# A separate order of work for the last batch of a three-stage mixer kernel

## The diff under test

The loop over the middle batches keeps its order (the removed `if more` tests were always true there). For the last batch:

- ScalarE makes tap 0 and the high part of each `x2` piece in turn, and then does sigmoid and high part of the gated product piece by piece; the copies of the projection's first half come after all of these.
- VectorE mixes the residual sums, the taps of both halves and the gated products in one fixed list, so that a row block's taps end at different times.
- TensorE's second projection goes row block by row block (m outside, c inside) into three other PSUM banks, each row block with its own wait.
- The last three output chunks are stored in three transfers of 128 tokens instead of one of 384.

```diff
+        bLast = [banks[i] for i in (6, 7, 3)]
...
+            def project_last(b):
+                for m in range(KT):
+                    pe.wait_ge(gh_done, b * U + KT + m + 1)
+                    pe.wait_ge(gl_done, b * U + KT + m + 1)
+                    for c in range(CH, NC):
+                        last = three(bLast[c - CH][:, 0:C], [t[:, m, c * P:(c + 1) * P] for t in uu],
+                                     [t[:, 2, m * C:(m + 1) * C] for t in ws], m == 0, m == KT - 1)
+                        if m == KT - 1:
+                            last.then_inc(out_ps, 1)
...
-                project(b0 + B - 1, 1, False)
+                project_last(b0 + B - 1)
...
+            def last_gated(b):
...
+                sigmoid_of(0, 0)
+                sigmoid_of(0, 1)
+                high_of(0, 0)
+                high_of(0, 1)
+                sigmoid_of(0, 2)
+                high_of(0, 2)
+                for m in range(KT):
+                    sigmoid_of(1, m)
+                    high_of(1, m)
+
+            def last_batch(b):
+                copy_out(b - 1, 1)
+                for th in range(2):
+                    high_u(b, th)
+                act.wait_ge(o_out[1], b * 16)
+                for i in range(U):
+                    th, m = divmod(i, KT)
+                    act.wait_ge(x2_done, b * U + i + 1)
+                    nc.scalar.activation(half(gatec, i), x2c[:, m, th * TH:(th + 1) * TH], ACT.Copy,
+                                         scale=cw[:, m, 0:1]).then_inc(tap0, 1)
+                    nc.scalar.activation(half(xs[0], i), x2_half(i), ACT.Copy).then_inc(xh_done, 1)
+                last_gated(b)
+                copy_out(b, 0)
+                for c in range(CH, NC):
+                    act.wait_ge(out_ps, b * U + c + 1)
+                    nc.scalar.activation(out_tile(c), bLast[c - CH][:, 0:C], ACT.Copy).then_inc(o_done, 1)
...
+            def last_mix(b):
...
+                u_sums(b)
+                nc.vector.memset(x2c[:, :, 0:PAD], 0.0)
+                x2_sums(b, 0, (0,))
+                tap(0, 0, 1)
+                x2_sums(b, 0, (1,))
+                tap(0, 0, 2)
+                tap(0, 1, 1)
+                tap(0, 0, 3)
+                x2_sums(b, 0, (2,))
+                tap(0, 1, 2)
+                tap(0, 0, 4)
+                tap(0, 1, 3)
+                x2_sums(b, 1, (0,))
+                tap(0, 2, 1)
+                tap(0, 1, 4)
+                tap(0, 2, 2)
+                x2_sums(b, 1, (1,))
+                tap(1, 0, 1)
+                tap(0, 2, 3)
+                tap(1, 0, 2)
+                x2_sums(b, 1, (2,))
+                tap(0, 2, 4)
+                value(0, 0)
+                tap(1, 0, 3)
+                value(0, 1)
+                tap(1, 1, 1)
+                tap(1, 0, 4)
+                value(0, 2)
+                tap(1, 1, 2)
+                tap(1, 2, 1)
+                tap(1, 1, 3)
+                tap(1, 2, 2)
+                value(1, 0)
+                tap(1, 1, 4)
+                tap(1, 2, 3)
+                tap(1, 2, 4)
+                value(1, 1)
+                value(1, 2)
...
+            def store_last(b, b0):
+                for c in range(CH, NC):
+                    sp.wait_ge(o_done, b * U + c + 1)
+                    sp.dma_start(out[b - b0, c * P:(c + 1) * P, :], out_tile(c)
+                                 ).then_inc(o_out[1] if c == NC - 1 else o_last, 16)
```

More of the change, by code:

```diff
@@ L245, in mixer @@
         cv = sem("cv")
+        o_last = sem("o_last")
         sg_done = sem("sg_done")
@@ L328, in angle_tiles, with last_tap @@
             return chunk(im, c), gatec[:, n, 0:TH]
+        LAST_TAPS = [(th, m, n) for th, m, n in (
[3 rows of a table added]
+        def last_tap(b, th, m, n):
+            return (TAPS - 1) * b * U + LAST_TAPS.index((th, m, n)) + 1
         def out_tile(c):
@@ L1064, in copy_out, with sigmoid_of, high_of, batch @@
                     nc.scalar.activation(out_tile(c), bOut[c][:, 0:C], ACT.Copy).then_inc(o_done, 1)
+            def last_gated(b):
+                def sigmoid_of(th, m):
+                    i = th * KT + m
+                    act.wait_ge(cv, last_tap(b, th, m, TAPS - 1))
+                    nc.scalar.activation(half(gatec, i), half(gatec, i), ACT.Sigmoid).then_inc(sg_done, 1)
+                def high_of(th, m):
+                    i = th * KT + m
+                    act.wait_ge(gv_done, b * U + i + 1)
+                    nc.scalar.activation(half(uu[0], i), half(gatec, i), ACT.Copy).then_inc(gh_done, 1)
+                sigmoid_of(0, 0)
[23 more added lines that the diff above has]
+                    nc.scalar.activation(out_tile(c), bLast[c - CH][:, 0:C], ACT.Copy).then_inc(o_done, 1)
             def blocks(b0):
-                def batch(b, pending, more):
+                def batch(b, pending):
                     if pending:
@@ L1074, in batch @@
                     high_x2(b, 1)
[L1075 to L1078, removed]
+                    high_x(b + 1, 0)
+                    copy_xx(b + 1, 0)
+                    copy_xx(b + 1, 1)
                     first_tap(b, 1)
-                    if more:
-                        copy_xx(b + 1, 2)
-                        copy_xx(b + 1, 3)
+                    copy_xx(b + 1, 2)
+                    copy_xx(b + 1, 3)
                     sigmoid(b, 0)
-                    if more:
-                        copy_xx(b + 1, 4)
-                        copy_xx(b + 1, 5)
+                    copy_xx(b + 1, 4)
+                    copy_xx(b + 1, 5)
                     high_gated(b, 0)
[L1088 to L1091, removed]
+                    high_x(b + 1, 1)
+                    angle_tables()
+                    trigs(b + 1, 0)
                     copy_out(b, 0)
-                    if more:
-                        trigs(b + 1, 1)
+                    trigs(b + 1, 1)
                     sigmoid(b, 1)
@@ L1098, in blocks @@
                 if b0 > 0:
+                    act.wait_ge(o_last, 32)
                     for th in range(2):
@@ L1110, in blocks @@
                         act.wait_ge(x_st[r], B * 32)
-                batch(b0, False, True)
+                batch(b0, False)
                 with act.Fori(b0 + 1, b0 + B - 1) as b:
-                    batch(b, True, True)
-                batch(b0 + B - 1, True, False)
-                copy_out(b0 + B - 1, 1)
+                    batch(b, True)
+                last_batch(b0 + B - 1)
             steps = phase1(first, slot)
@@ L1510, in values, with mix @@
                                             ALU.mult).then_inc(gv_done, 1)
-            def mix(b, more):
+            def mix(b):
                 u_sums(b)
@@ L1519, in mix, with tap, value @@
                 conv(b, 0, range(2, TAPS))
-                if more:
-                    conv(b, 1, (1,))
+                conv(b, 1, (1,))
                 values(b, 0)
[L1523 to L1527, removed]
-                values(b, 1)
+                conv(b, 1, (2,))
+                angles_and_taps(b)
+                values(b, 1)
+            def last_mix(b):
+                def tap(th, m, n):
+                    i = th * KT + m
+                    if n == 1:
+                        dve.wait_ge(tap0, b * U + i + 1)
+                    else:
+                        dve.wait_ge(cv, last_tap(b, th, m, n - 1))
+                    nc.vector.scalar_tensor_tensor(half(gatec, i), x2c[:, m, th * TH + n:th * TH + n + TH],
+                                                   cw[:, m, n:n + 1], half(gatec, i), ALU.mult,
+                                                   ALU.add).then_inc(cv, 1)
+                def value(th, m):
+                    i = th * KT + m
+                    dve.wait_ge(val_ps, b * U + i + 1)
+                    dve.wait_ge(sg_done, b * U + i + 1)
+                    nc.vector.tensor_tensor(half(gatec, i), banks[i][:, 0:TH], half(gatec, i),
+                                            ALU.mult).then_inc(gv_done, 1)
+                u_sums(b)
[36 more added lines that the diff above has]
+                value(1, 2)
@@ L1555, in blocks @@
                                             ALU.subtract).then_inc(wsl_done, 1)
-                mix(b0, True)
+                mix(b0)
                 with dve.Fori(b0 + 1, b0 + B - 1) as b:
-                    mix(b, True)
-                mix(b0 + B - 1, False)
+                    mix(b)
+                last_mix(b0 + B - 1)
             steps = phase1(first, slot)
@@ L1885, in blocks @@
                 store(b0 + B - 2, b0, 1)
-                for th in range(2):
-                    store(b0 + B - 1, b0, th)
+                store(b0 + B - 1, b0, 0)
+                store_last(b0 + B - 1, b0)
+                sp.wait_ge(o_last, (b0 // B + 1) * 32)
                 for o in o_out:
```

## The program it belongs to

```python
def _moe_ref(x, w_theta, w_tok_r, w_tok_i, w_ch):
    theta = x @ w_theta
    cos_t, sin_t = (np.cos(theta), np.sin(theta))
    zr = x * cos_t
    zi = x * sin_t
    yr = np.einsum('ts,bsd->btd', w_tok_r, zr)
    yi = np.einsum('ts,bsd->btd', w_tok_i, zi)
    u = x + (yr + yi)
    return (u + np.maximum(u @ w_ch, 0.0))

def _moe2_ref(x, w_val, conv_w, w_out):
    B, S, D = x.shape
    K = conv_w.shape[0]                                  # 5 taps
    xp = np.concatenate([np.zeros((B, K - 1, D)), x], axis=1)
    gate_pre = np.zeros((B, S, D))
    for k in range(K):
        gate_pre += conv_w[k][None, None, :] * xp[:, k:k + S, :]
    gate = 1.0 / (1.0 + np.exp(-gate_pre))
    val = x @ w_val
    return (gate * val @ w_out)

x = attention(q, k, v, a_re, a_im)                       # stage 1, a decayed linear attention
x = _moe_ref(x, ...)                                     # stage 2, "moe"
out = _moe2_ref(x, ...)                                  # stage 3, "moe2"
```

## Where the time went without the edit

| what | value |
|---|---|
| median of 3 runs | 584.72 us (581.29 to 585.18) |
| the profiled execution's own time, and its span | 586.12 us, 584.3 us |
| busy: PE, DVE, ACT, POOL | 535.9, 397.2, 347.8, 225.3 us |
| PE busy in 546.30 to 556.00 (9.70 us) | 9.70 us, granted clock 1.00 |
| PE busy in 556.00 to 572.00 (16.00 us) | 8.48 us, granted clock 0.80 |
| PE busy in 572.00 to 584.30 (12.30 us) | 5.71 us, granted clock 0.78 |
| DVE busy in 556.00 to 572.00 | 9.00 us |

### One profiled run, no edit

How to read it: one execution, slowest core, us unless ns; L and a number is a source line. 1 busy time by engine, 2 the same in 40 slices (tenths; PEclk the granted TensorE clock), 3 DMA queues, 4 the chain that set the end, 5 groups by cost and what they waited for, 6 DMA issues and landing times.

```text
span 584.3 us, 10102 instructions
## 1 busy us (share of the span) xinstructions
PE 535.9 (92%) x3738; PEld 490.5 (84%) x3738; DVE 397.2 (68%) x598; ACT 347.8 (60%) x576; POOL 225.3 (39%) x196
## 2 busy tenths in 40 slices
PE   1798999999999999989999999999999999999955
PEld 0367777887787788879999999999899998999944
DVE  4889888887888867899218982069950399711860
ACT  7997887776878766747217761256732377612531
POOL 1172243332424152834725722365332355304430
PEclk9899999998999999989999999999999999999987
DMA  9708759272736552010020010120101201001011
GB/s 233 171 17 340 174 177 231 62 185 78 166 97 150 142 180 83 1 41 1 1 73 10 1 40 1 42 81 2 40 1 40 81 0 39 2 1 40 1 41 45
DMA packets 63193, 45.45 MB, mean 78 GB/s; under 512 B 51120, under 2 KB 58032, under 8 KB 62896
## 3 DMA queue, kind: packets, MB, share of 16 engines
q1 hardware_dynamic: 63152, 44.91, 27.0%
HBM read 35.40 MB, written 9.44 MB: 77 GB/s over the span
## 4 chain that ended last, share of the span: by engine, by line
PE 66%; DVE 16%; ACT 7%; issue 7%; POOL 2%; DMA 1%; SPq 0%; DVEq 0%; POOLq 0%; ACTq 0%
PE bank L591 12%; PE bank L592 12%; PE bank L593 12%; PE bank L360 6%; PE bank L372 6%; DVE gate L1501 5%; PE bank L400 4%; PE bank L382 4%; PE bank L405 3%; PE bank L423 2%; PE bank L437 2%; DVE wtrl L1429 2%; PE bank L440 2%; DVE gate L1451 1%; DVE x L1451 1%
## 5 line engine op out<-in xcount | busy, mean ns | idle before, releaser
L1482 DVE TENSOR_TENSOR x<-bank,xt 128x384 f32<-128x384 f32 x24 | 13.4, 558 | 95.5 <-PE bank L593 95.5
L1501 DVE SCALAR_TENSOR_TENSOR gate<-x,cw,gate 128x384 f32<-128x384 f32 x96 | 72.7, 817 | 0.0
L1632 POOL TENSOR_TENSOR kk<-kk,tb 128x384 f32<-128x384 f32 x21 | 25.6, 1219 | 111.8 <-ACT tb L788 111.4
L372 PE MATMUL bank<-qt,kt 96*128 96x128 f32 x384 | 52.4, 280 | 7.5 <-DVE kt L1234 4.2
L372 PEld LDWEIGHTS bank<-qt,kt 96*128 96x128 f32 x384 | 46.7, 191 | 10.3 <-ACT qt L812 3.8
L1669 POOL TENSOR_TENSOR ul<-x,uh 128x384 fp32r<-128x384 f32 x24 | 23.9, 1020 | 78.5 <-ACT uh L1036 78.5
L591 PE MATMUL bank<-wtrh,zch 128*128 128x384 f32 x144 | 48.5, 337 | 1.0 <-DVE im L1445 0.6
L593 PE MATMUL bank<-wtih,zsl 128*128 128x384 f32 x144 | 48.1, 334 | 0.0
L591 PE MATMUL bank<-wtih,zsh 128*128 128x384 f32 x144 | 48.1, 334 | 0.0
L592 PE MATMUL bank<-wtrl,zch 128*128 128x384 f32 x144 | 48.1, 334 | 0.0
L592 PE MATMUL bank<-wtil,zsh 128*128 128x384 f32 x144 | 48.1, 334 | 0.0
(11 more groups left out here) (177 smaller groups left out, 1656.5 us busy)
## 6 DMA issues: line engine op xcount, KB each, us to landing
kk<-k_dram SPq DMA_DIRECT2D x8, 576.0 KB, 5.8
qq<-q_dram SPq DMA_DIRECT2D x8, 576.0 KB, 7.7
vv<-v_dram SPq DMA_DIRECT2D x8, 576.0 KB, 6.4
x_dram<-gate SPq DMA_DIRECT2D x16, 288.0 KB, 4.5
xt<-x_dram SPq DMA_DIRECT2D x4, 1152.0 KB, 5.4
re<-a_re_dram SPq DMA_DIRECT2D x7, 576.0 KB, 4.0
im<-a_im_dram SPq DMA_DIRECT2D x7, 576.0 KB, 5.0
wtr<-w_tr_dram SPq DMA_DIRECT2D x1, 2304.0 KB, 8.8
```

The source lines that it names most:

```text
L372: last = nc.tensor.matmul(bA[j][:, n * P:(n + 1) * P], kt[0:D2, cols], qt[0:D2, c % 2, cols], start=True, stop=True)
L1501: nc.vector.scalar_tensor_tensor(half(gatec, i), x2c[:, m, th * TH + n:th * TH + n + TH], cw[:, m, n:n + 1], half(gatec, i), ALU.mult, ALU ...
```

## Expected

The prediction took one chain of hand-overs in the tail to set the end. TensorE ending 8.0 us earlier plus 0.5 us from the stores gave 584.7 - 8.5 = 576.2 us, range 572.5 to 579.5.

## Measured

The kernel now needs 1.2% less time.

The changed kernel takes 577.18 us (median of 4 runs, 576.95 to 578.00) against 584.15 us for the kernel before (median of 4, 581.29 to 585.18). The ratio is 0.9882 with a 95% interval of 0.9847 to 0.9918: 7.0 us or 1.2% faster, and by the interval 0.8 to 1.5%. The profiled execution took 577.05 us with a span of 575.2 us, against 586.12 and 584.3. That of the kernel before lies 2.0 us above its median, so the traces show more than the 7.0 us.

The account below looks back on a forecast made before the run.

Parts of the forecast that it names:

- TensorE runs both projections without a gap and ends at about 569.7: Tail of the last batch: 54 projection matmuls run without idle time, so TensorE ends 8.0 us earlier.
- The first projection starts near 558.5, begins slow and costs 6.5 us: TensorE's first projection: start unchanged though the last residual sums come some 3 us later; same slow beginning and 6.5 us.
- the way in which the change would bring nothing: Late sums stall TensorE's value projection, all 54 matmuls stay slow (17.3 us): about 583.5 us; within 1% got chance 0.15.
- VectorE's mixed order brings the last tap to 561.5 and the last low part to 565: Second half: taps fill VectorE's waits; last tap at 561.5 instead of 563.5, last low part 565 instead of about 570.
- the row-block waits: TensorE's second projection: it takes each row block as soon as it is split; no separate size given.
- The term that was mis-sized: VectorE's taps: a price of 0.62 us each, used to place the last tap at about 561.5.
- the gap of 2.51 us ahead of the old values: VectorE before the change: values of the second half at 566.02, after its twelve taps and then three sigmoids.
- The second projection costs 4.7 us: TensorE's second projection: 27 matmuls at 0.17 us each, put at 4.7 us.
- Three stores bring 0.5 us: Final output store: three stores of a third each land about 0.5 us sooner than one of 576 KB.

## Review

### Why the prediction was right on the time and wrong on the cause

The main cause of the measured gain of 7.0 us: before, in the last batch, ScalarE copied the first projection's three results ahead of the second half's sigmoids, and the second projection waited for the whole half. The gate chain of the second half was thus tied to the end of the first projection (565.0 us), and TensorE idled 5.30 us and then ran the second projection at half its clock for 16 of 27 matmuls (7.43 us where the full clock takes 4.9). These lines of the kernel before show the wait (copies L1064, sigmoids L1054, low parts L1686, first matmul of the second projection L591):

```profile
561.55 0.49 ACT L1064 ACTIVATE x<-bank 128x384 f32<-128x384 f32 x1 [5.98 <-PE bank L593]
...
565.02 0.49 ACT L1064 ACTIVATE x<-bank 128x384 f32<-128x384 f32 x1 [1.07 <-PE bank L593]
565.40 1.34 ACT L1054 ACTIVATE gate<-gate 128x384 f32<-128x384 f32 x3
...
567.23 2.91 POOL L1686 TENSOR_TENSOR ul<-gate,uh 128x384 fp32r<-128x384 f32 x3 [8.90 <-ACT uh L1059]
...
570.28 0.66 PE L591 MATMUL bank<-wsh,uh 128*128 128x384 f32 x1 [5.30 <-POOL ul L1686]
```

The second half's taps had ended at 563.5, but its sigmoids began only behind the third copy. With only the copies moved behind the sigmoids the kernel before went from 584.4 to 580.5 us. With only the row-block projection it went to 581.7. With both and the three stores, and VectorE's and ScalarE's old order otherwise, it took 577.4, against 577.2 for the whole change. Moving the copies back in the changed kernel cost 4.6 us. The intervals of the two parts alone are wide (2.6 to 4.6 us for the copies, 2.3 to 5.0 for the row blocks), so the reading that the copies are the larger one rests on the medians and on the two runs that take one part out of the changed kernel: 4.6 us without the one (of which VectorE's new list, which waits behind the copies too, has a share), 2.1 without the other.

- **The time.** 576.2 us was forecast, with a range of 572.5 to 579.5, and 577.18 was measured. The gain was forecast at 8.5 us and is 7.0. That it came so near is in part luck, as two of its steps failed.
- **TensorE runs both projections without a gap and ends at about 569.7.** It does, and ends at 569.86.
- **The first projection starts near 558.5, begins slow and costs 6.5 us.** This step failed. The prediction put the last residual sums some 3 us later and expected no stall from it. The last one started at 551.18 instead of 546.93, 4.3 us later, so TensorE stood idle for 1.94 us inside the value projection and paid the slow pace there. The first projection started at 560.34 and took 4.7 us at the full clock. Both miss by 1.8 us, in opposite directions, so that the end at 565.0 came out right by luck. The prediction had named such a stall only in the way in which the change would bring nothing, with the slow pace lasting through all 54 matmuls; it lasted for about eleven of the value projection and was over before the first projection began.
- **VectorE's mixed order brings the last tap to 561.5 and the last low part to 565.** This step failed, and it was, beside the row-block waits, the reason the prediction gave for the early second projection. The last tap ended at 563.40 and the last low part at 567.16. Counted from the last token-mix sum, the last tap ended 25.96 us later, against 25.94 in the kernel before. The term that was mis-sized is the tap: the prediction took 0.62 us for each, though the second half's twelve took 8.57 us in the kernel before, 0.71 each, and the waits that the new order filled were given back, as the 24 taps took 18.72 us instead of 16.36. A tap alone takes 0.61 us, but two taps beside two GpSimd subtractions took 2.45. The miss did not move TensorE's end: the matmuls of the last row block started at 568.14, behind those of the other two, and its low part was there at 567.16. With VectorE's and ScalarE's old order put back and only the copies kept last, the kernel took 577.38 us: the order is worth 0.2 us, within the spread of the runs (0.7 us by the two traces, counted from the last token-mix sum to TensorE's last matmul).
- **Not weighed: the copies.** The prediction took the gap of 2.51 us ahead of the old values as the sigmoids' own time. It was ScalarE waiting for the first projection: with the copies last the same sigmoids ran behind the taps and the gap was gone. The row at 566.02 names ScalarE as the releaser; what held ScalarE stands one step further back, in its three copies, which ended at 565.5 (lines above). So, by the medians, the larger part of the gain came from a move that stands in none of the prediction's steps.
- **The second projection costs 4.7 us.** It took 4.84 us. (27 x 0.17 is 4.6; the spacing in the rows is 0.173, which gives 4.7.) With one wait for the whole half instead of the waits by row block it started 2.3 us later, counted from the last token-mix sum, and the kernel took 579.3 us.
- **Three stores bring 0.5 us.** This term had no row behind its size: the kernel before shows one store of 4.3 us and none of a third. The changed kernel took 577.25 us with one store and 577.18 with three. The stretch from the last matmul to the end took 5.3 to 6.1 us in four traces with three stores and 5.8 to 6.8 in four with one, so a gain of some tenths is neither shown nor excluded.

On the clock, the rows show TensorE at 2.4 GHz until it idles, and a second projection at the slow pace after 5.30 us of idle time and at the full pace after 0.79. The Trainium skill, "TensorE: Matmul & The Clock Gate", section "HAM oscillation — how this bites in real kernels", says that waits between bursts of matmuls let the clock fall, so that the work behind each wait starts slow; by that rule a gap costs twice, and the trace agrees for the gap of 5.30 us (granted clock 0.78 from 572.0 to the end before, 1.00 in both projections after). Not every gap cost twice: with only the copies moved TensorE idled 2.68 us and went on at the full pace.

On the taps, the Trainium skill, "SBUF — State Buffer", section "Who interferes with whom", says that a VectorE instruction with two SBUF inputs contends with a GpSimd instruction that reads SBUF. The traces agree with it: in the changed kernel nine of the 24 taps took 0.90 to 1.38 us, in the kernel before six took 0.70 to 1.37, and each of them overlaps a GpSimd instruction. No tap that overlaps none took over 0.62 us. What these long taps take beyond 0.61 us adds up to 5.1 us after and 3.3 before, 1.8 of the 2.36 us. That GpSimd's work is the cause is still argued, as no run took it away.

### What to carry to other kernels

Where an engine works in order, look at what stands ahead of the first instruction of the critical chain, not only at the chain: three cheap copies that wait for a slow producer held back a whole gate path, and moving them alone brought 4.0 of the 7.0 us. Split a wait for a whole half into waits for its pieces where the consumer can take them one by one, and judge the gap that this closes at its price plus the slow restart that may follow it. Filling the idle time of an engine is worth little (0.2 us here) if its partner on the same memory then slows it, as GpSimd's work seems to have done here, or if the filled work delays the one result that the busiest engine waits for.

### What the runs showed of the hardware

- Gaps of like length were followed by different paces. The slow pace came after 1.94 us of idle time in the changed kernel's value projection, after 2.10 us in the run that waits for the whole half, after 2.20 to 2.22 us ahead of the first projection in the kernel before and in the three runs with its order, and after 3.40, 3.67 and 5.30 us. It did not come after 2.68 us in the run with only the copies moved, nor after 0.79. Nor did it always begin with the first matmul: in the run that waits for the whole half TensorE ran 1.5 us at the full pace behind the gap before it fell.
- Kernels with such gaps have times in groups 3 to 4 us apart (578.2 and 581.4 with one wait for the whole half; 577.7 and 581.8 with only the second projection by row block). In the latter the mean granted clock of a run was 0.989 in both short runs and 0.983 to 0.987 in the eight long ones, which speaks for the clock. But with the copies moved back two runs at 0.990 and 0.991 took 582.20 and 581.41 us, no less than those at 0.983. Only one execution of each kernel is traced, and the cause is open.
- The last token-mix sum started at 536.1 to 537.6 us in the eight traces, with the same work ahead of it, so differences of up to 1.5 us between two single spans say little by themselves.
